# A narrower first chunk: 254 rows and eight steps alone instead of 382 rows and twelve

### What is the reference?

```python
# attention
scores = q @ k.T / 8 + bias_by_distance, masked to 0 <= rel < 128
x = softmax(scores) @ v                      # then 4 x 576 rows of 512
# first gated convolution, 512 -> 1024 -> 512
h = maximum(x @ w_in, 0)
conv = sum over 3 taps of conv_w[k] * h shifted
x = (h * sigmoid(conv)) @ w_out
# second, causal, 512 -> 512
pre = sum over 5 taps of conv_w2[k] * x shifted
y = (sigmoid(pre) * (x @ w_val)) @ w_out2
```

### Which lines change?

Chunk 0 gets 254 rows, the next four 412 and the last 414. Eight steps (two tiles) run alone, and eight blocks are spread over chunk 0 at other beats, up to step 24; chunk 1 takes the steps to 36 and chunk 2 those to 52 in eight blocks. The unrounded rows hold two tiles. The buffers that are sized by the widest chunk grow, and there are three buffers of turned rows and two of output rows.

```diff
-T_RING = 4
+T_RING = 3
...
-EDGES = (0, 382, 770, 1158, 1542, 1930, 2316)
+EDGES = (0, 254, 666, 1078, 1490, 1902, 2316)
...
-FIRST = 12
+FIRST = 8
...
-RUN_END = (28, 40, 52, 68, ALL_STEPS, ALL_STEPS)
+RUN_END = (24, 36, 52, 68, ALL_STEPS, ALL_STEPS)
...
-SLOTS = {0: ((1, 3, 5, 7, 12, 14, 16, 18), 19),
+SLOTS = {0: ((1, 4, 7, 10, 13, 15, 17, 19), 21),
          1: ((10, 12, 14, 16, 18, 20), 22),
-         2: ((10, 12, 14, 16, 18, 20), 22),
+         2: ((8, 10, 12, 14, 16, 18, 20, 22), 23),
          3: ((8, 10, 12, 14, 16, 18, 20, 22), 23),
          4: ((10, 12, 14, 16, 18, 20), 22)}
...
-PLAIN = 3
+PLAIN = 2
...
-Y_RING = 3
+Y_RING = 2
```

### Where does the old version spend its time?

One profiled execution on the slowest core, in us unless ns is written; L12 is line 12 of the kernel. 1 busy time (PEld: TensorE's weight loads), 2 busy tenths in 40 slices (PEclk: granted clock), 3 DMA queues, 4 the chain that ended last, 5 costly groups with the idle time before them and its releaser, 6 DMA issues.

```text
span 435.2 us, 8847 instructions
## 1 busy us (share of the span) xinstructions
PE 417.1 (96%) x3104; PEld 376.8 (87%) x3104; DVE 310.9 (71%) x1009; ACT 261.3 (60%) x789; POOL 86.0 (20%) x123
## 2 busy tenths in 40 slices
PE   6889988979999999999999999999999999999997
PEld 5555557869998999998899989889998999999997
DVE  5977888997788845789954877992787771766820
ACT  3877677856766447757556863566876425850321
POOL 2134444832700001500000510000340000330000
PEclk9999998999999999999999999999999999999999
DMA  8864202220002213002112002232000001000012
GB/s 298 309 213 141 69 8 71 74 50 0 2 2 62 74 55 91 2 0 74 50 46 88 2 0 75 75 110 86 2 0 11 6 18 55 2 0 2 1 55 92
DMA packets 24269, 25.77 MB, mean 59 GB/s; under 512 B 6048, under 2 KB 18336, under 8 KB 24224
## 3 DMA queue, kind: packets, MB, share of 16 engines
q1 hardware_dynamic: 23696, 24.93, 17.9%
q10 hardware_dynamic: 528, 0.26, 0.2%
HBM read 20.47 MB, written 4.72 MB: 58 GB/s over the span
## 4 chain that ended last, share of the span: by engine, by line
PE 85%; DVE 8%; ACT 3%; issue 2%; DMA 1%; DVEq 0%; ACTq 0%
PE bank L1096 21%; PE bank L1097 21%; PE bank L1098 21%; PE bank L1070 6%; PE bank L1023 5%; PE bank L1039 5%; PE bank L1153 4%; DVE probs_all L787 1%; DMA k_all<-k_t 1%; DVE gate L940 1%; DVE wide_all L819 1%; DVE wide_all L787 1%; DVE probs_all L819 1%; ACT bank L659 1%; DVE inverse L807 1%
## 5 line engine op out<-in xcount | busy, mean ns | idle before, releaser
L548 POOL TENSOR_TENSOR g_lo<-conv,g_hi 128x388 fp32r<-128x388 f32 (+3 forms) x48 | 50.3, 1051 | 269.4 <-ACT g_hi L681 269.2
L1096 PE MATMUL bank<-g_hi,w_hi 128*128 128x388 f32 (+3 forms) x288 | 100.4, 349 | 0.0
L1097 PE MATMUL bank<-g_lo,w_hi 128*128 128x388 f32 (+3 forms) x288 | 98.4, 342 | 0.0
L1098 PE MATMUL bank<-g_hi,w_lo 128*128 128x388 f32 (+3 forms) x288 | 98.0, 340 | 0.0
L879 DVE SCALAR_TENSOR_TENSOR conv<-bank,taps,conv 128x388 f32<-128x388 f32 (+3 forms) x96 | 59.0, 617 | 52.3 <-ACT conv L668 52.0
L1096 PE MATMUL bank<-x_hi,w_hi 128*128 128x390 f32 (+4 forms) x256 | 87.5, 342 | 1.9 <-DVE x_lo L860 1.9
L1097 PE MATMUL bank<-x_lo,w_hi 128*128 128x390 f32 (+4 forms) x256 | 87.0, 340 | 0.0
L1098 PE MATMUL bank<-x_hi,w_lo 128*128 128x390 f32 (+4 forms) x256 | 86.5, 338 | 0.0
L940 DVE SCALAR_TENSOR_TENSOR gate<-bank,taps,gate 128x388 f32<-128x388 f32 (+3 forms) x96 | 59.2, 616 | 4.8
L1096 PEld LDWEIGHTS bank<-g_hi,w_hi 128*128 128x128 f32 x288 | 54.7, 190 | 0.1
L1097 PEld LDWEIGHTS bank<-g_lo,w_hi 128*128 128x128 f32 x288 | 54.8, 190 | 0.0
(11 more groups left out here) (71 smaller groups left out, 584.6 us busy)
## 6 DMA issues: line engine op xcount, KB each, us to landing
w_raw<-panels SPq DMA_DIRECT2D x12, 512.0 KB, 6.3
q_tile<-q_t SPq DMA_DIRECT2D x16, 256.0 KB, 3.3
v_tile<-v_tiles SPq DMA_DIRECT2D x16, 256.0 KB, 2.9
k_all<-k_t SPq DMA_DIRECT2D x15, 256.0 KB, 4.0
y_t<-y_sb SPq DMA_DIRECT2D x8, 193.0 KB, 1.9
y_t<-y_sb SPq DMA_DIRECT2D x8, 191.0 KB, 1.9
y_t<-y_sb SPq DMA_DIRECT2D x8, 97.0 KB, 1.7
y_t<-y_sb SPq DMA_DIRECT2D x8, 95.0 KB, 1.7
```

The lines of the kernel that those rows point to most:

```text
L548: pool.tensor_tensor(g1_lo[:, m, 0:w], conv[n % DEPTH][:, 0:w], g1_hi[:, m, 0:w], ALU.subtract).then_inc(g1_lo_done, 1)
L1096: pe.matmul(out, w_hi[:, p, col:col + P], hi(k), start=start, stop=False)
L1097: pe.matmul(out, w_hi[:, p, col:col + P], lo(k), start=False, stop=False)
L1098: last = pe.matmul(out, w_lo[:, p, col:col + P], hi(k), start=False, stop=stop)
```

### How fast was the old version?

| what | value |
|---|---|
| time, median of 3 runs (lowest to highest) | 437.72 us (436.31 to 438.97) |
| the profiled execution's own time | 436.97 us |
| its span | 435.2 us |
| TensorE matmul busy | 417.1 us (96%) |
| VectorE busy | 310.9 us (71%) |
| ScalarE busy | 261.3 us (60%) |
| GpSimd busy | 86.0 us (20%) |
| 65 to 76 us: TensorE, VectorE, ScalarE busy | 8.93, 9.46, 8.29 of 11 us, granted clock 0.84 |
| store of output rows, issue to landing | 1.7 to 1.9 us |
| chain that ended last | TensorE 85%, VectorE 8%, ScalarE 3%, issue 2%, DMA 1% |

### What happened to the run time?

New time over old: 1.0198, so slower.

The changed kernel took 446.64 us, the median of 4 runs (444.87 to 447.37), and the kernel before 437.77 us beside it; the ratio is 1.0198, with a 95% interval of 1.0154 to 1.0243. The profiled execution took 447.37 us with a span of 445.6 us, 10.4 us more than the span of before (435.2 us). It was the slowest of the four, so the differences in its trace add up to more than the 8.9 us between the medians.

A forecast was written before the change was run, and what follows sets the result against it. Bounds: engine hops before chunk 0, gapless TensorE from chunk 1, VectorE nearly as full between. 15 us earlier against 15.5 us returning gave about 0.5 us, perhaps 2 us off for clock: 436.0 us (430.5 to 441.0).

The forecast's parts named there:

- half a microsecond more: Whole span: 15 us earlier up to chunk 0's end against 15.5 us returning later, a sum of about 0.5 us, within error.
- chunk 0 would get 8 us shorter: Chunk 0: about 58 us instead of 66, ending near 82 us, with VectorE getting only some 6 to 8 us less.
- what moves behind chunk 0: After chunk 0: two attention blocks cost 5.6 us, 128 rows of input and of down products about 5 us each; 15.5 us.
- the 2 us taken off for less clock loss: Chunk 0: a little less loss of TensorE's clock may take 2 us off.
- The start: Before chunk 0: with eight steps alone its products start at about 24 us instead of 30.81, 6.5 us earlier.
- strongest way to slower: Chunk 0 waits for panels and GpSimd's splitting, keeps half its 8 us, TensorE's clock drops: 441 us; no separate chance given.
- The smaller rings cost nothing: Buffers of turned and output rows: fewer cost nothing, since TensorE has mixed three steps back and stores land in 1.9 us.

### Why was the prediction wrong?

Forecast was 436.0 us (430.5 to 441.0), next to no change; measured were 446.64 us. In the span, the forecast had half a microsecond more, less 2 us for the clock, and the trace has 10.4 us more. The step that failed first is that chunk 0 would get 8 us shorter: it got 4.4. The second is that what moves behind chunk 0 would cost 15.5 us: it cost 21.4, 3.7 of them in a place that the sum had at nothing. The third is the 2 us taken off for less clock loss, for which nothing spoke: its rows showed a loss before the change (0.84 from 65 to 76 us) and no reason for it to shrink. The granted clock in chunk 0 fell from 0.97 to 0.92, and in chunk 1 from 1.00 to 0.97.

**The main cause.** The narrower chunk 0 takes work off TensorE and little off VectorE, so VectorE and the hand-overs to and from it come to hold that stretch; what is moved out of chunk 0 is then paid in full by TensorE, which from chunk 1 on has next to no gap. On the chain of waits in chunk 0 VectorE has 15.1 of 66.0 us before the change and 34.6 of 61.6 after it, TensorE 34.6 and 11.2. In chunk 0 TensorE's busy time fell by 10.3 us, VectorE's by 5.1, and the time by 4.4 us (65.98 to 61.59). Behind it the kernel got 21.4 us longer.

That VectorE holds the end of chunk 0 was shown by taking work off it alone. With its sixteen taps of chunk 0 (each adds a shifted, weighted copy of rows to the second convolution's gate) cut to 8 columns, the changed kernel took 444.14 us instead of 446.64; the single runs overlap, but in the traces chunk 1 starts 3.1 us earlier and the rest takes as long. The kernel before, cut in the same way, took 433.39 us instead of 437.77, and in its trace chunk 1 starts 2.1 us earlier. With VectorE busy as long (50.05 us against 50.02) but chunk 0's eight blocks at the beats of the kernel before, the changed kernel took 442.73 us: 3.9 of the 8.9 us lost are the new beats. That twelve steps alone instead of eight is faster still was seen at both sets of beats, by 2.9 us (443.79) and by 1.6 us (441.15, on another chip).

**The start: right.** Chunk 0's products were forecast at 24 us, 6.5 us earlier, and came at 24.18 us.

**Chunk 0: the right engine, too small a length.** Forecast was 58 us, ending near 82; it took 61.6 us and ended at 85.8. The forecast took VectorE's saving at 6 to 8 us and let the stretch shrink by the upper end of it; the saving was 5.1 (and 5.1 again at the old beats, with the same number of VectorE's instructions in the stretch as before), because VectorE's instructions shrink less than their rows. A tap went from 610 to 476 ns (-22%) for a third fewer rows, which is 1.05 ns for a row and about 0.21 us that stay however short it is; with 8 columns it lasted 220 ns. The Trainium skill, VectorE: DVE Perf Modes, section on the TRN2 errata, says that VectorE's operations from SBUF carry a fixed extra cost per instruction rather than a factor; the taps read PSUM as well as SBUF, and these three durations agree with a fixed part. The other part of the miss is the placing of the beats, which the forecast did not look at. In the kernel before, and in the changed one with the old beats, the last four taps come after the low part of the last tile's rows, for which TensorE waits; in the changed kernel all sixteen taps come before it, and the four and the low part beside them are 2.3 us of work. From 68.9 to 85.7 us VectorE is busy for 16.0 of 16.8 us and TensorE for 8.9, and at the end TensorE waits 5.8 us for VectorE.

Earlier, at the start of the down products, it is the other way round. The timeline of VectorE there, changed kernel (idle time ahead of an instruction in brackets), and the window from 56 to 63 us (length, then busy us of PE, PEld, DVE, ACT and POOL, granted clock, DMA share, GB/s):

```profile
56.23 0.15 DVE L799 TENSOR_SCALAR guarded<-total 128x1 f32<-128x1 f32 x1 [0.88 <-ACT probs_all L587]
...
58.34 0.23 DVE L787 CUSTOM_DVE_ANT_0 probs_all<-bank,bias 128x64 f32<-128x64 f32 x1 [1.41 <-PE bank L1023]
...
60.91 0.69 DVE L860 TENSOR_TENSOR x_lo<-bank,x_hi 128x512 fp32r<-128x512 f32 x1 [1.15 <-ACT x_hi L633]
62.84 0.17 DVE L922 COPY bank<-history 128x4 f32<-128x4 f32 x1 [1.23 <-ACT x_hi L699]
```

```profile
56.00:63.00 7.00, 7.00 (x70) 6.00 (x71) 2.84 (x18) 5.05 (x18) 1.33 (x3) 0.79 0.31 93
```

Between 55 and 63 us VectorE stands idle four times, 4.7 us in all, while TensorE, after a wait of 2.2 us up to 54.3 us, is busy throughout the window at a granted clock of 0.79. There VectorE waits for TensorE and ScalarE, and part of the loss is the clock. That the old beats win 3.9 us back is measured; how much of it is the four taps, the idle time or the clock was only read from the traces.

**Two blocks and 128 rows come back at TensorE's price: right in kind, 15.5 us forecast, 21.4 measured.** The forecast counted 5.6 us for two blocks and about 10 for the rows. It had priced the same 128 rows of the down products at 5.7 us where they leave chunk 0 and at about 5 where they come back; at its own 0.53 us for a split product of 386 rows both kinds together are 11.2 us. Chunk 2 grew by 8.7 us where chunks 3 and 4, whose blocks stay the same in number, grew by 3.55 each; so the blocks cost about 5.2. Chunk 1 holds 3.7 us that are not moved work (next point); the rest, 21.4 - 5.2 - 3.7, is 12.5 us for rows. At full clock the 96 passes of the up products took 17.17 us at 390 columns and 18.27 at 414, about 0.48 ns a column; for 128 rows in 192 passes that is an estimate of 11.7 us. The 12.5 are what the other terms leave over and were not measured alone.

**What was not in the sum at all: chunk 1, 3.7 us.** After TensorE's wait of 5.8 us the changed kernel's chunk 1 begins at half the clock. Windows of the up products of chunk 1 and of the stretch behind them, after:

```profile
85.77:105.78 20.01, 20.01 (x96) 19.71 (x97) 10.66 (x19) 12.47 (x25) 6.79 (x8) 0.90 0.00 1
105.78:117.21 11.43, 9.79 (x106) 8.51 (x106) 9.89 (x38) 8.68 (x28) 4.54 (x6) 1.00 0.00 0
```

Before:

```profile
96.79:113.96 17.17, 17.17 (x96) 17.17 (x97) 13.58 (x27) 12.23 (x26) 6.92 (x8) 1.00 0.00 1
113.96:126.24 12.28, 12.28 (x106) 11.06 (x106) 10.84 (x38) 9.05 (x28) 4.96 (x8) 1.00 0.01 2
```

The 96 passes of after took 20.01 us at a granted clock of 0.90; the 96 of chunk 2, at the same width and full clock, took 18.27, so 1.7 to 1.8 us are the clock. Before, they ran at 1.00. In the second row of after TensorE is busy for only 9.79 of 11.43 us, and in that of before for all of 12.28: the value products of chunk 0 have 254 columns, TensorE is through with them sooner, and it then waits 0.44 and 1.20 us for a block's turned probabilities, which ScalarE copies behind its work on the gates. The second value product with its wait took 3.54 us against 2.95 for the first, and the attention work behind it 3.83 us against 2.56 before: 1.9 us. That the narrow value products are the reason was not tested alone.

**The other side as it was written.** The forecast's strongest way to slower was GpSimd, late with panels and their splitting, and a clock that drops in the gaps: 441 us. The clock did drop, from 0.97 to 0.92 in chunk 0. Chunk 0 kept 4.4 of its 8 us, near the half that this rival gave it, but not by its way, and that match is luck. GpSimd held next to nothing: it waited 20.8 us for panels between 20 and 90 us, but in chunk 0 VectorE shows no wait for it, TensorE none over the whole span, and ScalarE one of 0.2 us.

**The smaller rings cost nothing: right.** Alone on the kernel before they took 437.42 us against 437.61.

**What stays open.** The widths were not tried alone, with twelve steps alone and 28 steps by the end of chunk 0: by the sizes in the kernel the rows of chunk 1's attention then bring its buffers to 229,152 bytes of a partition, and its arena has 226,800. So the 3.4 us that are left with twelve steps alone and the beats of the kernel before for the other six blocks (441.15 against 437.77 us) contain the narrower chunk 0, the run that ends at step 24, and the two blocks in chunk 2 together. In the trace of that run chunk 1 starts 17.3 us earlier than before (79.45 against 96.79) and the rest takes 21.3 us longer (359.75 against 338.41). In all five runs with the narrow chunk 0 the rest took 359.5 to 359.8 us, whatever was done in chunk 0.

### What carries over to other kernels?

Before work is moved out of a stretch, ask which engine holds that stretch and what the work costs that engine there, and what it costs the engine that holds the place it goes to; here 10 us of TensorE's time were taken from a stretch in which VectorE was nearly as full and then held it, and two blocks and 128 rows were put where TensorE had no gap. An engine whose instructions have a fixed part gains less from narrower tiles than their width says (here 22% off a tap for a third fewer rows), so a first chunk with a fixed count of instructions does not shrink with its rows. Where blocks of another chain are spread over a stretch, read beat by beat where the engine that holds it stands idle and what stands in its queue ahead of the instruction that others wait for: the same blocks at other beats were worth 3.9 us.

### What did the runs show of the hardware?

After a wait of 5.8 us TensorE's first passes of 414 columns started 0.34 to 0.35 us apart, and from 89.7 us on 0.19 us apart. From the timeline of TensorE, changed kernel:

```profile
85.77 0.71 PE L1096 MATMUL bank<-x_hi,w_hi 128*128 128x414 f32 x1 [5.80 <-DVE x_lo L860]
...
87.66 0.55 PE L1098 MATMUL bank<-x_hi,w_lo 128*128 128x414 f32 x1
88.00 0.55 PE L1096 MATMUL bank<-x_hi,w_hi 128*128 128x414 f32 x1
...
90.26 0.35 PE L1098 MATMUL bank<-x_hi,w_lo 128*128 128x414 f32 x1
90.44 0.35 PE L1096 MATMUL bank<-x_hi,w_hi 128*128 128x414 f32 x1
```

The Trainium skill, TensorE: Matmul & The Clock Gate, Part 1, has back-to-back matmuls start N / 1.2 GHz apart at the lower clock, which for 414 columns is 0.345 us and is what this trace shows. At the full clock it has N / 2.4 GHz + 2.5 ns, which for 414 columns is 175 ns; here the steady distance was 188 ns for 414 columns from 401 to 409 us, so the measurement decides.

A busy figure of a narrow stretch misleads: the kernel before had TensorE busy for 89% of chunk 0 and VectorE for 84%, and yet 4.7 us less work for VectorE alone in front of chunk 1 (twelve taps, 0.39 us shorter each) took 4.4 us off the kernel by the medians and 2.1 us in the traces.
